# Seven widths of expert bodies on TensorE, with the second layer's first tile laid down once an expert

**Trace summary.** How to read it: one execution, slowest core, us unless ns; L and a number is a source line. 1 busy time by engine, 2 the same in 40 slices (tenths; PEclk the granted TensorE clock), 3 DMA queues, 4 the chain that set the end, 5 groups by cost and what they waited for, 6 DMA issues and landing times.

```text
span 527.7 us, 8872 instructions
## 1 busy us (share of the span) xinstructions
PE 504.1 (96%) x3262; PEld 423.1 (80%) x3262; DVE 312.8 (59%) x649; ACT 222.1 (42%) x373; POOL 209.3 (40%) x237
## 2 busy tenths in 40 slices
PE   7979999999999999999999999899999999999992
PEld 7858888888888887888888787789898888888881
DVE  4996765454366663227888536654444677747850
ACT  2555455533322222213433536235464467746620
POOL 3783533000000001100333452407667498988931
PEclk9899999999999999999999999899999999999997
DMA  8895433399400000101233353266683559847000
GB/s 281 236 298 160 145 85 136 114 322 282 160 4 1 2 0 17 65 1 40 82 118 110 123 202 105 78 195 196 253 295 120 199 232 340 296 169 240 24 28 31
DMA packets 27564, 76.31 MB, mean 145 GB/s; under 512 B 5615, under 2 KB 5743, under 8 KB 27504
## 3 DMA queue, kind: packets, MB, share of 16 engines
q1 hardware_dynamic: 23232, 68.88, 39.6%
q0 software_dynamic: 3840, 6.32, 3.3%
q10 hardware_dynamic: 432, 0.33, 0.2%
HBM read 62.87 MB, written 18.91 MB: 155 GB/s over the span
## 4 chain that ended last, share of the span: by engine, by line
PE 84%; DVE 5%; POOL 3%; issue 3%; DMA 1%; ACT 1%; POOLq 0%; DVEq 0%; ACTq 0%
PE bank L1213 11%; PE bank L1215 11%; PE bank L1214 11%; PE bank L1259 9%; PE bank L1260 8%; PE bank L1261 8%; PE bank L1226 4%; PE bank L1447 3%; PE bank L1449 3%; PE bank L1448 3%; PE bank L1171 2%; PE bank L1205 2%; PE bank L1445 2%; POOL w_lo L357 2%; PE bank L1228 2%
## 5 line engine op out<-in xcount | busy, mean ns | idle before, releaser
L357 POOL TENSOR_TENSOR w_lo<-raw,w_hi 128x256 fp32r<-128x256 f32 x128 | 110.8, 900 | 116.0 <-ACT w_hi L341 115.9
L341 ACT ACTIVATE w_hi<-raw 128x1024 fp32r<-128x1024 f32 x80 | 82.8, 1052 | 3.9 <-DMA raw<-dense_units 3.8
L626 ACT ACTIVATE g<-bank 128x512 f32<-128x512 f32 x48 | 28.8, 600 | 125.1 <-PE bank L1215 125.1
L1213 PE MATMUL bank<-x_hi,w_hi 128*128 128x512 f32 x192 | 76.7, 400 | 0.3 <-DVE x_lo L849 0.3
L1259 PE MATMUL bank<-w_hi,g_hi 128*128 128x512 f32 x192 | 77.0, 401 | 0.0
L1260 PE MATMUL bank<-w_lo,g_hi 128*128 128x512 f32 x192 | 75.8, 395 | 0.0
L1261 PE MATMUL bank<-w_hi,g_lo 128*128 128x512 f32 x192 | 75.8, 395 | 0.0
L1215 PE MATMUL bank<-x_hi,w_lo 128*128 128x512 f32 x192 | 75.6, 394 | 0.0
L1214 PE MATMUL bank<-x_lo,w_hi 128*128 128x512 f32 x192 | 75.5, 393 | 0.0
L856 DVE SCALAR_TENSOR_TENSOR g<-g,bank 128x512 f32<-128x512 f32 x48 | 32.9, 685 | 65.5 <-ACT g L626 65.5
L357 DVE TENSOR_TENSOR w_lo<-raw,w_hi 128x1024 fp32r<-128x1024 f32 x48 | 62.5, 1301 | 5.3 <-ACT w_hi L341 5.1
(11 more groups left out here) (139 smaller groups left out, 950.6 us busy)
## 6 DMA issues: line engine op xcount, KB each, us to landing
raw<-expert_units SPq DMA_DIRECT2D x64, 512.0 KB, 5.2
raw<-dense_units SPq DMA_DIRECT2D x16, 512.0 KB, 5.6
tile_in<-attention_tiles SPq DMA_DIRECT2D x12, 592.0 KB, 6.8
dispatched_rows<-empty SPq DMA_DIRECT2D x24, 257.0 KB, 13.1
slot_rows<-dispatched_rows SPq DMA_DIRECT2D x24, 257.0 KB, 4.2
tile_in<-attention_tiles SPq DMA_DIRECT2D x12, 384.0 KB, 4.2
column<-gate_columns SPq DMA_DIRECT2D x8, 256.0 KB, 3.3
out<-rows,e_token POOLq DMA_INDIRECT x24, 4.9
```

The source lines that it names most:

```text
L341: act.activation(w_hi[u % RING][:, :], raw[u % RING][:, :], ACT.Copy).then_inc(s_whi, 1)
L357: last = engine.tensor_tensor(w_lo[u % RING][:, part], raw[u % RING][:, part], w_hi[u % RING][:, part].bitcast(F32), ALU.subtract)
L1213: pe.matmul(dst, hi[w_at], m_hi, start=first, stop=False)
```

**Timings so far.**

| | us |
|---|---|
| median of 3 runs | 529.37 (527.89 to 530.62) |
| profiled execution, its own time | 529.52 |
| its span in the profile | 527.7 |
| TensorE (PE) busy | 504.1, 96% of the span |
| TensorE weight load (PEld) busy | 423.1, 80% |
| VectorE (DVE) busy | 312.8, 59% |
| ScalarE (ACT) busy | 222.1, 42% |
| GpSimd (POOL) busy | 209.3, 40% |

**Task.**

```python
# T = 1536 rows of DM = 512; E = 8 experts; F = 1024; capacity = 384 rows an expert
expert_idx = np.argmax(x @ w_gate, axis=1)       # each row goes to one expert
...                                              # disp[e, n] = n-th row of expert e
h = np.maximum(np.einsum('ecd,edf->ecf', disp, w1), 0.0)
y = np.einsum('ecf,efd->ecd', h, w2)
...
out[i] = gate_w[i] * y[expert_idx[i], pos[i]]
```

**Modification.** TensorE's bodies get seven widths: 128, 160, 192, 224, 256, 320 and 384. VectorE and ScalarE keep theirs. A body of 160 makes one matmul of 2 x 160 columns and one of 160 a step; in its bank the two halves still stand 192 apart. A body of 224 makes three matmuls of 224. A body of more than one tile now ends with a jump to a body that stands once an expert, which has the second layer's tile 0, the places of the hints for the next expert and the choice of its body. A body of 128 has all this itself, and there the places of the hints stand behind the first layer. The place in a block of 256 instructions at which a body begins is set for the new widths too.

```diff
+    PE_WIDTHS = [P, P + HALF // 2, P + HALF, 2 * P - HALF // 2] + list(range(2 * P, CAP + 1, HALF))
...
-    BODY_AT = {P: 0, P + HALF: 120, 2 * P: 80, 2 * P + HALF: 64, 3 * P: 48}
+    BODY_AT = {0: 0, P: 0, P + HALF // 2: 120, P + HALF: 120, 2 * P - HALF // 2: 80, 2 * P: 80, 2 * P + HALF: 64, 3 * P: 48}
...
+        halves_of = lambda w: -(-w // HALF) * HALF
...
-                        both = h[:, 0:2 * cols].rearrange("p (a s) -> p a s", a=2)
-                        pe.matmul(both, w_hi[u % RING][:, c:c + P], parts[:, :, k, 0:cols],
+                        both = h[:, 0:2 * halves_of(cols)].rearrange("p (a s) -> p a s", a=2)
+                        pe.matmul(both[:, :, 0:cols], w_hi[u % RING][:, c:c + P], parts[:, :, k, 0:cols],
                                   start=(k == 0), stop=False)
...
-                choose(WIDTHS)
+                choose(PE_WIDTHS)
...
             def laid_behind(e, w):
-                at_ = len(WIDTHS) * e + WIDTHS.index(w) + 1
-                if at_ < len(WIDTHS) * E:
-                    e, w = at_ // len(WIDTHS), WIDTHS[at_ % len(WIDTHS)]
+                if w == PE_WIDTHS[-1]:
+                    return f"tile0_{e}", 0
+                if w:
+                    w = PE_WIDTHS[PE_WIDTHS.index(w) + 1]
                     return f"expert{e}_{w}", w
+                return (f"expert{e + 1}_{P}", P) if e + 1 < E else None
...
+            def lead_on(e, announced, w, name):
+                if e + 1 < E:
+                    go_on(e + 1, announced, name, laid_behind(e, w))
+                else:
+                    leave(lambda: pe.br("experts_end"), count[e], w or PE_WIDTHS[-1], name, laid_behind(e, w))
+
+            def lowest_tile(e, w, half, hooks):
+                announced = announce(e + 1) if e + 1 < E else None
+                tile_outputs(e, 0, half, hooks)
+                lead_on(e, announced, w, f"after{e}_{w}")
+
             def expert(e, w):
-                announced = announce(e + 1) if e + 1 < E else None
+                first = tiles_of(w) - 1
+                there = pe.mark_branch_hint_location() if first else None
                 for f in range(EFT):
                     expert_hidden(e, f, w)
...
-                for j in reversed(range(SLT)):
-                    if j <= first:
-                        tile_outputs(e, j, (j + 1) * P > w, lambda f: between(j, f))
-                    else:
-                        pe.sem_inc(s_Yupper[j], 1)
-                if e + 1 < E:
-                    go_on(e + 1, announced, f"after{e}_{w}", laid_behind(e, w))
-                else:
-                    leave(lambda: pe.br("experts_end"), count[e], w, f"after{e}_{w}", laid_behind(e, w))
+                for j in reversed(range(1, SLT)):
+                    if j > first:
+                        pe.sem_inc(s_Yupper[j], 1)
+                        continue
+                    tokens = lambda f: two_transposes(e + 1, 0) if (j, f) == (first, FIRST_TOKENS) else None
+                    tile_outputs(e, j, (j + 1) * P > halves_of(w), tokens)
+                if first:
+                    leave(lambda: pe.br(f"tile0_{e}").branch_hint(there), count[e], w, f"upper{e}_{w}",
+                          laid_behind(e, w))
+                    return
+
+                def tokens(f):
+                    if f == FIRST_TOKENS:
                         two_transposes(e + 1, 0)
-                    if (j, f) == (0, LAST_TOKENS[first == 0]):
+                    if f == LAST_TOKENS[True]:
                         two_transposes(e + 1, 2)
+                lowest_tile(e, w, False, tokens)
+
+            def shared_tile(e):
+                lowest_tile(e, 0, False, lambda f: two_transposes(e + 1, 2) if f == LAST_TOKENS[False] else None)
...
             for e in range(E):
-                for w in WIDTHS:
+                for w in PE_WIDTHS:
                     with nc.body(f"expert{e}_{w}"):
                         expert(e, w)
+                with nc.body(f"tile0_{e}"):
+                    shared_tile(e)
```

More of the change, by code:

```diff
@@ L1496, in choose @@
                         jump = lambda: pe.br(f"expert{e}_{w}").branch_hint(announced[w])
-                        leave(jump, count[e], w, name, behind if w == WIDTHS[0] else None)
+                        leave(jump, count[e], w, name, behind if w == PE_WIDTHS[0] else None)
                         return
@@ L1503, in choose @@
                             choose(part, name + side)
-                choose(WIDTHS, name)
+                choose(PE_WIDTHS, name)
             def two_transposes(e, k):
@@ L1511, in expert @@
             def expert(e, w):
-                announced = announce(e + 1) if e + 1 < E else None
+                first = tiles_of(w) - 1
+                there = pe.mark_branch_hint_location() if first else None
                 for f in range(EFT):
                     expert_hidden(e, f, w)
-                first = tiles_of(w) - 1
-                def between(j, f):
-                    if (j, f) == (first, FIRST_TOKENS):
+                for j in reversed(range(1, SLT)):
[4 more added lines that the diff above has]
+                    tile_outputs(e, j, (j + 1) * P > halves_of(w), tokens)
@@ L1541, in _ @@
                     announced = announce(0)
-            go_on(0, announced, "first", (f"expert0_{WIDTHS[0]}", WIDTHS[0]))
+            go_on(0, announced, "first", (f"expert0_{PE_WIDTHS[0]}", PE_WIDTHS[0]))
             for e in range(E):
-                for w in WIDTHS:
+                for w in PE_WIDTHS:
                     with nc.body(f"expert{e}_{w}"):
                         expert(e, w)
+                with nc.body(f"tile0_{e}"):
+                    shared_tile(e)
             nc.switch_bb("experts_end")
```

**Forecast.** TensorE was taken to set the pace in the experts' stretch. Narrower matmuls take 1.5 x 0.6 + 0.5 = about 1.4 us off, jumps and later hints add 0.7 us; forecast 528.7 us, range 525.8 to 532.5.

**Effect.** Slower: a run takes 1.8% more time than it did.

The changed kernel takes 539.25 us (median of 4, 536.15 to 542.6) against 529.9 us of the kernel before: ratio 1.0181, 95% interval 1.0149 to 1.0214. It is slower by 1.8%, some 9.5 us. The profiled execution has a span of 537.2 us, against 527.7 us.

The account below looks back on a forecast made before the run.

Parts of the forecast that it names:

- the charge for the second jump: Second jump in six experts: 0.7 us in all, later hints included, since hinted jumps can be free.
- The way to the other side: TensorE stands half a microsecond at each of some twelve jumps, instructions missing: 6 us, 534 us; chance of over 0.5% slower 0.22.
- The later hints: Hints for the next body come only some 24 matmuls ahead; their cost is inside the 0.7 us for all jumps.
- The gain of narrower matmuls: Experts' first layer: 0.6 us per 160 body after longer stalls, at most 0.5 us for 224; about 1.4 us off.
- the stall on VectorE: In 192 bodies turned 160, VectorE keeps 192 columns; a longer stall cuts the 0.9 us saving to 0.6 us an expert.

**Why the prediction was wrong.**

The prediction was 528.7 us with a range up to 532.5: a small gain from narrower matmuls, and a small charge for the second jump. Measured were 539.25 us, slower by 1.8%, against 529.9 us before.

**The main cause.** In the experts that ran in 160 or 192 bodies, the code of the shared tile-0 body was fetched only after the jump to it had begun, and TensorE stood still until it was there. In the profiled execution the 16 KB packets of the instruction queue that these jumps waited for started 3.0, 1.0 and 1.0 us behind the jumps, and the three jumps took 5.41, 3.29 and 3.72 us. At the matmuls, the distances across the jumps are 4.19, 2.46 and 2.32 us where 0.23 us is usual: 8.3 us lost. Behind the longest of them TensorE ran at the lower of its two clock levels (1.2 GHz): eight matmuls took 0.43 us each in place of 0.23 and a ninth 0.29, another 1.6 us. Behind the two shorter ones the clock stayed at its upper level. The profile's windows of the kernel after show it (stretch, its length, busy times of the engines with counts, granted clock, DMA share, GB/s):

```profile
433.00:438.00 5.00, 4.36 (x12) 3.45 (x13) 0.78 (x1) 0.00 (x0) 3.43 (x4) 0.66 0.01 3
438.00:442.00 4.00, 4.00 (x24) 3.40 (x23) 2.25 (x3) 2.99 (x5) 0.57 (x1) 1.00 0.41 130
```

Together that is 9.9 us. From the first expert's first matmul to the last matmul of all, the kernel before took 169.7 us (347.22 to 516.92) and the changed one 179.8 us (346.60 to 526.39), 10.1 us more. Smaller gains and losses elsewhere nearly cancel.

The shared tile-0 body alone, with the five widths of before, took 536.68 us, and its three jumps 3.5, 2.8 and 2.9 us. The seven widths alone took 530.21 us, ratio 1.0004. And the changed kernel with nothing but the 160 and 192 bodies moved from place 120 to place 40 in their block of 256 instructions took 530.73 us, ratio 1.0015 (0.9982 to 1.0048). The changed kernel and four variants of it with the tile-0 body left six traces, with three jumps out of 160 or 192 bodies in each. Of these eighteen, the seven with the fetch 1.5 to 9.4 us ahead of them took 0.3 to 0.8 us, and the eleven with the fetch 0.4 to 3.0 us behind took 2.7 to 5.4 us. Each of the eleven ended 1.28 to 1.45 us after its packet had landed, whenever it had begun; that ties the wait to the packet. The eighteen jumps out of wider bodies in the same traces had the fetch 2.2 us or more ahead and took 0.41 us at most.

The Trainium skill, page "Runtime: NRT & Kernel Launch", section "Instruction fetch mechanics", says that a taken branch to code outside what has been fetched must wait for a DMA of that code. The trace agrees, with 2.7 to 5.4 us for such a branch here. The page also says that code comes in blocks of 16 KiB; the instruction queue's 44 packets in 0.72 MB agree.

**The step that failed: the charge for the second jump.** The prediction set 0.7 us for all new jumps and the later hints together, because before the change a jump into a 192 body left no gap between matmuls. That was true and said nothing of the new jumps. A jump to the next expert at the end of a whole body came late enough for the fetch; the new jump stands ahead of tile 0's 24 matmuls. The trace of the kernel before even held one such wait: the jump out of the last expert, with its fetch 0.97 us behind it (514.19 us), took 3.4 us. It had no hint, and it held up no matmul, since no expert follows.

```profile
L1531 PEldq COMPARE_BRANCH  x1: 3397/3397/3397, 513.2 to 513.2; - x1
```

It held the numbers for the others too: in its first two 192 bodies, the fetch that came ahead of the final jump started 15.5 and 14.3 us after the one at the entry (413.86 and 429.37; 476.12 and 490.38 us), and the final choice began only at 433.5 and 495.0 us. The new jump stands ahead of 24 matmuls at 0.233 us and 0.6 us of transposes, some 6.2 us earlier: at 427.3 and 488.8 us by these numbers, ahead of the fetches at 429.37 and 490.38 us. This is worked out afterwards and takes the fetches as they stood, which a change of the code can move. The prediction looked at gaps between matmuls, not at when the code came.

**The way to the other side** was named, TensorE standing at jumps because code isn't there, but spread over twelve jumps of half a microsecond, 6 us. In truth three jumps cost 2.1 to 4.0 us each at the matmuls, and the other three into tile 0 and the eight into the next body cost nothing visible (0.3 to 0.5 us in the sequencer, which is 2 us ahead).

**The later hints** (for the next expert's body, which now stand in the tile-0 body) were feared for nothing: some 24 matmuls ahead was enough. The jumps into the next body behind them took at most 0.50 us.

**The gain of narrower matmuls**, forecast at 1.4 us net of longer stalls, was sized fairly for the matmuls and then given back elsewhere. Two 160 bodies and one 224 body ran. A step of 160 (one matmul of 320 columns and one of 160) costs 0.263 us in the median, as forecast, against 0.287 of 192, so the 64 steps of the two bodies save 1.5 us of matmul time; with the stall on VectorE inside them their first layers are 0.53 and 0.54 us shorter, where the forecast said 0.6. A 224 matmul costs 0.112 us against 0.12 (361.90 to 372.69 for the first layer against 361.68 to 373.15), which saves 0.7 us. The timeline of the kernel after, a 160 and a 224 body:

```profile
485.01 0.35 PE L1228 MATMUL bank<-e_in,w_hi 128*128 128x320 f32 x1
485.20 0.24 PE L1230 MATMUL bank<-e_in,w_lo 128*128 128x160 f32 x1
485.27 0.34 PE L1228 MATMUL bank<-e_in,w_hi 128*128 128x320 f32 x1
...
364.20 0.27 PE L1217 MATMUL bank<-e_in,w_lo 128*128 128x224 f32 x1
364.32 0.28 PE L1215 MATMUL bank<-e_in,w_hi 128*128 128x224 f32 x1
364.43 0.27 PE L1216 MATMUL bank<-e_in,w_hi 128*128 128x224 f32 x1
```

That is 2.2 us of shorter matmuls. With the seven widths alone, the waits on VectorE in the first layer grew by 0.8 and 0.4 us, and the wait ahead of the sixth expert's first matmul from 0.8 to 1.8 us. Ahead of that one ScalarE waits for the stores of earlier rows before it makes the expert's input. This wait of ScalarE in the kernel before (446 to 455 us), then with the seven widths alone (448 to 455 us):

```profile
ACT rows L751 <- DMA out<-rows,e_token: 1.9, 1, 1.9
...
ACT rows L753 <- DMA out<-rows,e_token: 2.5, 1, 2.5
```

Together the waits grew by 2.2 us, as much as the matmuls saved; the experts' stretch took 169.4 us against 169.7, a gain of 0.3 us in the profiled executions where 1.4 had been forecast. The prediction had the stall on VectorE, but not the wait for the stores, which it could have read before the change.

**What stays open** is what sets the moment of the second fetch in a body, the one that the jump to tile 0 waits for when it comes late. With the narrow bodies at place 40 in their block it came ahead of five of six jumps, at 190 of two of three, at 80 and 120 of none of nine. A count of instructions to the end of a block foretold neither place 80 nor the way in which place 40 works, and the same kernel differed in it by 2.3 us at one jump and 7.8 us at another between two executions. Traffic on the DMA engines was not tested as a cause. It can't be all of it: the changed kernel's jump at 517.03 us had its fetch 1.0 us behind it although the engines had been idle (share 0.01 from 515.0 to 517.9 us). But ahead of the latest fetch of all, 3.0 us behind its jump, they were full (share 1.03 from 420.0 to 427.3 us, 1.01 to 429.3) and came free just before it started. With the narrow bodies at place 40, on the other hand, a fetch started at 422.46 us in the midst of full traffic (share 0.98 from 416.0 to 422.4 us). A run without the hints is missing as well. That moving the bodies takes the loss away is shown; why these places do it is not.

**What to carry to other kernels.**

Before code is shared by a jump, look in the trace for the instruction queue's packets and the branch instructions. In these traces a jump whose target's fetch started 1.5 us or more ahead of it took at most 0.8 us, and one whose fetch started behind it at least 2.7 us; a gapless jump elsewhere proves this for its own place alone. A hint early in the body is no promise that the fetch is early. When matmuls on a saturated TensorE get shorter, check the next waits of that stretch (the helper engine, the stores that free a buffer) before the saving is counted.

**What the hardware showed that I had not expected.**

Eleven jumps took 2.7 to 5.4 us although a hint for each had stood 13 us and more ahead of it. A fetch of 16 KB took 0.9 to 2.2 us as a packet in the kernel after; in the worst case it started only 3.0 us after the jump had begun, and the jump ended 1.4 us after the packet had landed (430.29 + 1.07 = 431.36; 427.31 + 5.41 = 432.72 us). And a 224-column matmul with its own weights costs 0.112 us, hardly less than the 0.12 us of one with 256 columns, while a pair of one 256-column and one 128-column matmul costs 0.23 us, hardly less than two of 256. From 256 to 224 columns the distance falls by 6% where the columns fall by 12.5%; no run has matmuls of 128 columns alone.
